# Block 0's output sums three chunks behind the product, and layer 2's w_out staged behind block 1's tail copies

**Profile.** How to read it: one execution, slowest core, us unless ns; L and a number is a source line. 1 busy time by engine, 2 the same in 40 slices (tenths; PEclk the granted TensorE clock), 3 DMA queues, 4 the chain that set the end, 5 groups by cost and what they waited for, 6 DMA issues and landing times.

```text
span 1256.6 us, 19185 instructions
## 1 busy us (share of the span) xinstructions
PE 1216.5 (97%) x5188; PEld 970.5 (77%) x5188; DVE 1166.5 (93%) x1878; ACT 1161.0 (92%) x2181; POOL 1108.7 (88%) x875
## 2 busy tenths in 40 slices
PE   5887999999999999999999999999999999999998
PEld 3333788888888888888888888888888888888877
DVE  7776999999999999999999999999999999999933
ACT  5666999999999999999999999999999999999954
POOL 7445999999999999999999999999999999966664
PEclk9997999999999999999999999999999999999999
DMA  8653133321322332131333224123323212010000
GB/s 199 143 115 83 35 81 72 72 59 39 91 56 59 72 80 67 46 78 46 75 72 72 59 52 98 37 58 71 80 60 84 60 39 55 14 22 22 5 22 17
DMA packets 64693, 80.65 MB, mean 64 GB/s; under 512 B 15816, under 2 KB 42184, under 8 KB 64328
## 3 DMA queue, kind: packets, MB, share of 16 engines
q1 hardware_dynamic: 63384, 77.46, 26.3%
q0 software_dynamic: 1200, 1.97, 1.4%
HBM read 57.49 MB, written 9.98 MB: 54 GB/s over the span
## 4 chain that ended last, share of the span: by engine, by line
PE 91%; DVE 4%; ACT 2%; issue 2%; DMA 0%; POOL 0%; DVEq 0%; SPq 0%; ACTq 0%
PE h L768 9%; PE h L769 9%; PE h L770 9%; PE h L771 9%; PE h L772 9%; PE acc L775 9%; PE acc L785 9%; PE acc L782 9%; PE acc L779 9%; PE acc L776 9%; PE acc L846 1%; PE acc L847 1%; DVE early L1288 1%; DVE early L1315 1%; DVE early L1282 1%
## 5 line engine op out<-in xcount | busy, mean ns | idle before, releaser
L695 POOL TENSOR_TENSOR g_lo<-late,g_hi 128x512 fp32r<-128x512 f32 x255 | 343.5, 1347 | 57.9 <-ACT g_hi L1068 39.7
L685 POOL TENSOR_TENSOR g_lo<-early,g_hi 128x512 fp32r<-128x512 f32 x240 | 324.2, 1351 | 4.5 <-ACT g_hi L1045 4.5
L1323 DVE SCALAR_TENSOR_TENSOR late<-late,h 128x512 f32<-128x512 f32 x256 | 175.0, 684 | 42.5 <-ACT late L1056 41.2
L1276 DVE SCALAR_TENSOR_TENSOR early<-early,coef,h 128x512 f32<-128x512 f32 x256 | 190.3, 743 | 25.9 <-ACT early L1017 25.2
L768 PE MATMUL h<-x_hi,w_in_hi 128*128 128x512 f32 x511 | 203.8, 399 | 8.6 <-DVE early L1315 7.8
L769 PE MATMUL h<-x_lo,w_in_hi 128*128 128x512 f32 x511 | 200.2, 392 | 0.0
L770 PE MATMUL h<-x_hi,w_in_lo 128*128 128x512 f32 x511 | 200.2, 392 | 0.0
L771 PE MATMUL h<-x_tail_hi,w_in_tail 128*128 128x512 f32 x511 | 199.9, 391 | 0.0
L772 PE MATMUL h<-x_tail_lo,w_in_tail 128*128 128x512 f32 x511 | 199.7, 391 | 0.0
L656 POOL TENSOR_TENSOR mix<-x_win,mix_w 128x768 f32<-128x768 f32 x105 | 181.0, 1751 | 18.0 <-PE acc L925 14.8
L775 PE MATMUL acc<-g_hi,w_out 128*128 128x512 f32 x496 | 193.7, 391 | 0.7 <-ACT g_hi L1045 0.6
(11 more groups left out here) (122 smaller groups left out, 2451.6 us busy)
## 6 DMA issues: line engine op xcount, KB each, us to landing
mix_w<-mix_weights SPq DMA_DIRECT2D x75, 192.0 KB
mix_w<-mix_weights SPq DMA_DIRECT2D x75, 144.0 KB
x_win<-in_x SPq DMA_DIRECT2D x15, 393.0 KB, 3.2
mix_w<-mix_weights SPq DMA_DIRECT2D x60, 96.0 KB
mix_w<-mix_weights SPq DMA_DIRECT2D x60, 72.0 KB
out_y<-late SPq DMA_DIRECT2D x16, 256.0 KB, 2.1
late<-late SPq DMA_DIRECT2D x31, 128.0 KB, 2.2
x_tail_hi<-tail_hi SPq DMA_DIRECT2D x60, 64.0 KB, 2.0
```

What stands on the lines that cost most here:

```text
L685: nc.gpsimd.tensor_tensor(g1_lo[p][:, :], neg_g[p], g1_hi[p][:, :].bitcast(F32), ALU.subtract).then_inc(g1_lo_ready, 1)
L695: nc.gpsimd.tensor_tensor(g2_lo[p][:, :], gate[p], g2_hi[p][:, :].bitcast(F32), ALU.subtract).then_inc(g2_lo_ready, 1)
```

**Old kernel.**

| | before |
|---|---|
| time, median of 3 runs | 1258.99 us (1258.22 to 1262.83) |
| profiled execution: time, span | 1258.38 us, 1256.6 us |
| TensorE busy | 1216.5 us, 97% |
| VectorE, ScalarE, GpSimd busy | 93%, 92%, 88% |
| granted TensorE clock, mean | 0.988 |
| granted clock 80 to 100, 100 to 120, 120 to 140 us | 0.83, 0.74, 0.74 |
| TensorE busy, each 20 us from 20 to 160 | 13.29, 17.76, 18.34, 15.90, 12.46, 16.85, 19.33 us |
| one tap on TensorE at full clock (two lines) | 0.86 + 0.43 us |

**Task.**

```python
# attention-like mixing: softmax over 7 taps, weighted sum of 7 shifted rows
w = exp(w - max(w)); w = w / (sum(w) + 1e-9)          # (2, 4096, 8 heads, 7 taps)
x = einsum('bshk,bskhg->bshg', w, x_windows)          # 8192 tokens x 192
# layer 1: 192 -> 2048 -> 192 with a rational function
h = x @ w_in
g = (a0 + a1*h + a2*h**2 + a3*h**3) / (1 + |b0|*|h| + |b1|*h**2 + 1e-6)
x = g @ w_out
# layer 2: 192 -> 2048 -> 192
h = x @ w_in2
y = (h * clip(h + 3, 0, 6) / 6) @ w_out2
```

**Patch.** Block 0's sums follow the product by three chunks (PLAIN_LAG 3 for 2), and TensorE gets one more filler matmul at step 3. The load of the first half of layer 2's w_out moves in the SyncE queue from the start of segment -1 to behind the copies of block 1's tail; its rounding moves from steps 11 and 15 to 17, its splits from 13 and 16 to 17 and 18. Layer 2's w_in is split earlier: the main part at steps 14 to 16 (before 15 to 19), the tail at 11, 12, 14 and 16 (before 13, 14, 15 and 25), with the last tail quarter rounded at 16 (before 20).

```diff
--- before.py
+++ after.py
@@ -292,7 +292,7 @@
 
 
         PLAIN = NC
-        PLAIN_LAG = 2
+        PLAIN_LAG = 3
         OUT1_LAG = 4
         IN2_LAG = 1
         OUT2_LAG = 3
@@ -329,20 +329,20 @@
 
 
         IN_HI = {13: ((1, 0),), 14: ((1, 1),), 15: ((1, 2), (1, 3),)}
-        TAIL_HI = {9: ((1, 0),), 10: ((1, 1),), 13: ((1, 2),), 20: ((1, 3),)}
-        OUT_HI = {1: ((0, 0),), 3: ((0, 1),), 5: ((0, 2),), 7: ((0, 3),), 11: ((1, 0),), 15: ((1, 1),), 20: ((1, 2), (1, 3),)}
-        OUT_LO = {2: ((0, 0),), 3: ((0, 1),), 8: ((0, 2),), 9: ((0, 3),), 13: ((1, 0),), 16: ((1, 1),), 21: ((1, 2),), 22: ((1, 3),)}
+        TAIL_HI = {9: ((1, 0),), 10: ((1, 1),), 13: ((1, 2),), 16: ((1, 3),)}
+        OUT_HI = {1: ((0, 0),), 3: ((0, 1),), 5: ((0, 2),), 7: ((0, 3),), 17: ((1, 0), (1, 1)), 20: ((1, 2), (1, 3),)}
+        OUT_LO = {2: ((0, 0),), 3: ((0, 1),), 8: ((0, 2),), 9: ((0, 3),), 17: ((1, 0),), 18: ((1, 1),), 21: ((1, 2),), 22: ((1, 3),)}
         EXP_1, SUM_1, RECIP_1, SCALE_1 = 0, 0, 2, 4
 
         IN1_HI = {0: (2,), 2: (3,)}
         IN1_LO = {2: (2,), 3: (3,)}
-        IN_LO = {15: ((1, 0),), 17: ((1, 1),), 18: ((1, 2),), 19: ((1, 3),)}
-        TAIL_LO = {13: ((1, 0),), 14: ((1, 1),), 15: ((1, 2),), 25: ((1, 3),)}
+        IN_LO = {14: ((1, 0),), 15: ((1, 1),), 16: ((1, 2), (1, 3),)}
+        TAIL_LO = {11: ((1, 0),), 12: ((1, 1),), 14: ((1, 2),), 16: ((1, 3),)}
 
 
 
         BUSY_HEAD = (0, 0, 3, 3, 3, 3, 3, 3, 3, 3, 3, 3, 3)
-        BUSY = {2: 12, 3: 3}
+        BUSY = {2: 12, 3: 4}
 
 
         EARLY_NUM = 1
@@ -495,8 +495,6 @@
                     sp.wait_ge(acc1_added, NW * half + NW)
                     sp.dma_start(w_slot(out_slot[half]), w_half(w_out2, half)).then_inc(out2_staged[half], 16)
 
-                if s == -1:
-                    stage_out2(0)
                 if s == 0:
 
                     sp.wait_ge(in_lo[1], 4)
@@ -529,6 +527,8 @@
                     load_x(s + 3)
                 if is_block(s + 2):
                     copy_tail(s + 2)
+                if s == -1:
+                    stage_out2(0)
                 if is_block(s + 3):
                     load_mix_w(s + 3, slice(A_TAPS, K), mix_w_b)
                 if s == -1:
```

**Estimate beforehand.** In block 0 a loop between engines was taken as the limit, with no single engine busy. Gains of 5.7 and 7 us made 12.7, less 2 to 3, giving 1248.5 us, 8 in 10 between 1243 and 1256.

**Outcome.** New time over old: 0.9849, so faster.

The changed kernel takes 1241.94 us (median; lowest 1241.5) against 1260.91 us for the kernel before in the runs beside it: a ratio of 0.9849, 95% interval 0.9818 to 0.9880. The profiled executions span 1240.3 us after and 1256.6 us before, 16.3 us apart; the medians are 19.0 us apart, as the profiled run of the kernel before was one of its faster ones (1258.38 us). One of the four runs of the changed kernel took 1300.44 us at a granted clock of 0.893 in place of 0.993 and stays out of the ratio. The forecast, 1248.5 us, named the right side and too small a gain; the time lies just under its range of 1243 to 1256.

What follows compares the result with a forecast made beforehand.

Steps and rivals of the forecast that it cites:

- The loop, not one busy engine: Block 0: waits between engines cost 4.95 us a chunk; lag three takes the sums out, leaving VectorE's 3.9 to 4.0 us.
- Chunks 3 to 9: Block 0, chunks 3 to 9: VectorE becomes the bound, gaining 6 x 0.95 = 5.7 us.
- Chunks 9 to 13: Block 0, chunks 9 to 13: taps on TensorE make it the bound near 4.8 us, so no gain counted.
- The two long pairs: Block 0, 90.37 to 114.47 us: pairs of 12.6 and 11.5 us should take about 9 and 8, gaining 7.
- Take off 2 to 3 us: Deduction of 2 to 3 us for later last sums and w_out, its rounding and splits, and early weight rounds loading ScalarE.
- The way to the other side: Later w_out splits and loads delay block 0's sums copy and first layer-2 chunks, TensorE at half clock, ending at 1264 us.

**Why the prediction was right in kind and too small in size.**

The main cause of the measured gain is the order of TensorE's queue in block 0. With a lag of two the two fp32 sum matmuls of a chunk waited for VectorE's latest quotient while the next product stood behind them, so ScalarE and VectorE got that product only after the wait and the sums. With a lag of three the sums belong to a quotient that is already there. The wait itself does not go away, because in the kernel's code the next product waits for that same quotient; what leaves the loop is the time of the sums, about 2.1 us at full clock (49.47 to 51.60 us) and 3.9 at half (90.37 to 94.28 us). The lag changed alone took the kernel from 1260.39 to 1242.49 us (ratio 0.9864); the moved load, rounding and splits without the lag took 1259.67 us (ratio 0.9996).

Two kinds of step failed: a deduction for the moved staging that cost nothing, and three terms of the gain in block 0 that were mis-sized or left out. Point by point, in spans of the trace (16.3 us gained, 10.2 us forecast); a step of VectorE is counted from the start of its first operation for a chunk (L1276) to the next:

- **The loop, not one busy engine, bounds block 0, and the longer lag breaks it.** Right. VectorE's wait for ScalarE ahead of its first operation of a step fell from 25.2 to 9.4 us in total, and in a stretch without taps a step takes 3.90 us (91.36 to 95.26 us), the 3.9 us read off VectorE before.
- **Chunks 3 to 9 gain 5.7 us.** The size was off: 2.94 us. The forecast let VectorE set the step there at 3.9 to 4.0 us; the six steps took 26.73 us instead of about 24. The taps of block 1 account for 1.6 us of the excess: the forecast put them only at chunks 9 to 13, while the code's table ADD_STEPS_1, which was read wrongly, has them at steps 6 to 10 and twice at 12. With a tap TensorE's own work is 4.53 us a chunk (product 1.38, tap 1.29, sums 1.86 us), which is what steps 6 to 10 take after the change. Step 3 accounts for another 1.3 us, as it took 5.31 us: behind a wait of 4.10 us product 3, the fillers and the start of the first sums ran at half clock, so product 4 came only at 34.14 us (rows below).
- **Chunks 9 to 13 gain nothing.** Off by 1.97 us. TensorE's work with a tap was priced at 4.8 us, against 4.53 measured, while the old steps there took 20.20 / 4 = 5.05 us. TensorE-bound did not mean unchanged.
- **What stands ahead of chunk 3 was left out of the sum.** It gained 2.48 us: VectorE went from its step 2 to its step 3 in 7.48 us before and 5.00 us after. In both kernels TensorE waited some 4 us there for the same quotient, but before, the first sums ran next, 3.5 us long and mostly at half clock, and product 3 stood behind them; after, product 3 ran next.
- **The two long pairs, from 90 to 115 us, gain 7 us.** Right: 7.19 us from VectorE's step 14 to 18, and the pairs took 8.92 and 8.13 us where 9 and 8 were forecast. The forecast read both parts of the price off the rows, the order and the half clock. With a lag of two and twelve filler matmuls in each of the three waits of 3.2 us, the kernel took 1256.08 us (ratio 0.9971), and from step 14 to 18, at full clock, it took 20.54 us against 24.24 before. So the clock is about half of this term, 3.70 us of the 7.19.
- **Take off 2 to 3 us for the later load of w_out, its rounding and its splits.** This step failed. From step 18 to 24 the change gained 1.17 us more instead; the lag alone gained 0.81 us there. After the change the second half of w_out is asked for at 98.64 us and rounded at 108.93, and nothing on the path waits for it. The lag alone, with every load and split where it was, ended at 1242.49 us against 1241.94 for the whole change, so the staging neither costs nor gives anything clear of noise.
- **The way to the other side,** late splits that hold up the copy of block 0's sums and drop TensorE to half clock, did not come: TensorE's only wait from 36 to 140 us other than for VectorE's quotient is 0.2 us. The clock did fall from about 104.3 to 107.5 and from 118 to 121.2 us, behind waits of 2.80 and 2.25 us for the quotient; with the lag alone, where no split had moved, it fell in the same two places (0.50 from 102 to 105 and from 118 to 121 us).

The terms that failed add up: -2.8 for chunks 3 to 9, +2.0 for 9 to 13, +2.5 ahead of chunk 3, and +3.7 for the deduction that turned into a gain. With the 0.4 us by which the traces already differ at step 2, and +0.2 at the long pairs, that is 6.0 of the 6.1 us missed. In the medians the miss is 6.6 us. That the miss is not larger is in part luck: without the term that was too large it would have been 8.9 us.

The start of block 0's sums, before (timeline of TensorE):

```profile
28.27 2.05 PE L846 MATMUL acc<-early,late 128*128 128x512 f32 x2 [4.21 <-DVE early L1315]
30.25 1.57 PE L847 MATMUL acc<-early,late 128*64 128x512 f32 x2
31.75 0.50 PE L768 MATMUL h<-x_hi,w_in_hi 128*128 128x512 f32 x1
```

and after:

```profile
27.79 0.79 PE L768 MATMUL h<-x_hi,w_in_hi 128*128 128x512 f32 x1 [4.10 <-DVE early L1315]
...
30.09 1.91 PE L930 MATMUL h<-x_hi,w_in_hi 128*128 128x512 f32 x4
31.80 1.41 PE L846 MATMUL acc<-early,late 128*128 128x512 f32 x2
33.14 1.07 PE L847 MATMUL acc<-early,late 128*64 128x512 f32 x2
34.14 0.50 PE L768 MATMUL h<-x_hi,w_in_hi 128*128 128x512 f32 x1
```

On why the sums weigh so much: a plain fp32 matmul of 512 columns with 128 output rows takes 0.86 us here, against 0.23 us for one of the product's. The Trainium skill, "FP8 and Floating Point Precision", section "TensorE Precision Notes", says that true fp32 makes four passes through the array; the ratio of 3.7 here roughly agrees.

On the clock: in the kernel before, the granted clock was 0.50, which is the 1.2 GHz level, from 90 to 96 us, behind a wait of TensorE of 3.25 us, and the sums took 2.08 and 1.97 us in place of 1.12 and 1.07. The Trainium skill, "TensorE: Matmul & The Clock Gate", section "HAM oscillation — how this bites in real kernels", describes bursts of matmuls between waits (there for a DMA) that each start on a throttled clock. The bursts behind the three waits of 3.2 us here agree, and where fillers were put into those waits the matmuls behind them ran at full clock; behind shorter waits the traces show both levels, as the last section tells.

**What to carry to other kernels.**

When no engine is full, look in the chain of waits for the piece that stands in an in-order queue between a wait and the work that feeds the others, and ask what of it nobody needs yet: two matmuls, together 1.9 us, that served only the accumulator held up the whole next chunk. One step more of lag cost nothing here: it needed no further buffer, and no wait of VectorE for the sums shows up to 180 us. When pricing what is left, add up each engine's own work for every step, with the side jobs at the steps where the schedule really puts them. Do not subtract for moved loads and splits unless a row shows that something on the path waits for them.

**What the runs showed of the hardware that was not expected.**

The same wait of TensorE is not always followed by the same clock. In the kernel before, a wait of 2.50 us for VectorE at step 4 was followed by sums at the full clock (timeline of TensorE):

```profile
39.58 1.12 PE L846 MATMUL acc<-early,late 128*128 128x512 f32 x2 [2.50 <-DVE early L1315]
```

In the kernel before with twelve fillers each added at steps 14, 16 and 18, whose work is the same up to there, a wait of 2.49 us at the same step was followed by half clock:

```profile
40.34 2.08 PE L846 MATMUL acc<-early,late 128*128 128x512 f32 x2 [2.49 <-DVE early L1315]
```

That, with a slower start, is why the kernel with the added fillers reaches VectorE's step 14 at 92.45 us and the kernel before at 90.23. In the changed kernel a wait of 2.26 us ended at 82.58 us, the first four matmuls of the product behind it ran at the full clock, and only the sums from 83.89 us on were at half: the clock can fall while TensorE works. With one filler fewer at step 3 the same wait, again 2.26 us, was followed by sums at the full clock (1.02 us at 84.06 us). So the half-clock time of one trace is one sample, and a gain of 1 or 2 us that rests on it needs the medians: the kernel before spread from 1257.88 to 1263.26 us over 17 runs.
